# The order of GpSimd's last activation sum and the second unit's weight sums

## The edit

GpSimd's program for the attention calls the last activation sum of the first super-block ahead of the four weight sums of unit 1, in place of behind them. Both functions stay as they are, with their waits. All later super-blocks keep their order.

```diff
             w_sums(pool, ff, 0)
             x_sums(pool, ff, 0)
+            x_last_sum(pool, ff, 0)
             w_sums(pool, ff, 1)
-            x_last_sum(pool, ff, 0)
```

## The program it belongs to

```python
def _attn_ref(q, k, v, w_phi):
    def phi(x):
        proj = np.einsum('bhsd,df->bhsf', x, w_phi)
        proj = proj - np.max(np.abs(proj), axis=-1, keepdims=True)
        return np.concatenate([np.exp(proj), np.exp(-proj)], axis=-1)
    q_p, k_p = (phi(q), phi(k))
    kv = np.einsum('bhsf,bhsd->bhfd', k_p, v)
    z = np.sum(k_p, axis=2)
    num = np.einsum('bhsf,bhfd->bhsd', q_p, kv)
    den = np.einsum('bhsf,bhf->bhs', q_p, z)[..., None] + 1e-06
    return num / den            # 4 x 8 x 576 x 64

# x = the attention output as 2304 x 512
a = x @ w1                      # 512 x 1024
b = x @ w2
x = (a * b @ w3) @ w_out        # 1024 x 1024, 1024 x 512
r = np.maximum(x @ w_in, 0.0)   # 512 x 2048
return (r * r) @ w_out2         # 2048 x 512
```

## Baseline

| | before |
|---|---|
| measured time, median of 3 | 901.01 us |
| span of the profiled execution | 903.3 us |
| PE busy | 888.2 us (98%) |
| DVE busy | 580.8 us (64%) |
| ACT busy | 408.7 us (45%) |
| POOL busy | 220.2 us (24%) |
| PE in the chain of waits that ended last | 49% |
| PE waiting for ACT L983 from 190 to 300 us | 4.3 us, 1 time |
| PE waiting for DVE L1112 from 190 to 300 us | 1.8 us, 1 time |

### One profiled run, no edit

One profiled execution on the slowest core, in us unless ns is written; L12 is line 12 of the kernel. 1 busy time (PEld: TensorE's weight loads), 2 busy tenths in 40 slices (PEclk: granted clock), 3 DMA queues, 4 the chain that ended last, 5 costly groups with the idle time before them and its releaser, 6 DMA issues.

```text
span 903.3 us, 15642 instructions
## 1 busy us (share of the span) xinstructions
PE 888.2 (98%) x6068; PEld 790.6 (88%) x6068; DVE 580.8 (64%) x732; ACT 408.7 (45%) x675; POOL 220.2 (24%) x223
## 2 busy tenths in 40 slices
PE   8999999999799999999999999999999999999998
PEld 7878888787689999999999998889888988988897
DVE  5655555555576676666656688777787676666652
ACT  4544454445434344334433473444444444634333
POOL 0100000002452326232543215331161313113100
PEclk9999999999999999999999999999999999999999
DMA  7444534534331114111421243121314122141201
GB/s 233 138 134 128 163 93 141 158 106 159 94 121 62 37 52 180 48 47 48 161 73 48 70 152 128 62 79 48 140 71 155 55 65 75 48 149 61 70 24 70
DMA packets 62023, 89.19 MB, mean 99 GB/s; under 512 B 29840, under 2 KB 40464, under 8 KB 61200
## 3 DMA queue, kind: packets, MB, share of 16 engines
q1 hardware_dynamic: 61968, 88.45, 30.0%
HBM read 74.13 MB, written 14.30 MB: 98 GB/s over the span
## 4 chain that ended last, share of the span: by engine, by line
PE 49%; DVE 1%; ACT 0%; issue 0%; DVEq 0%; ACTq 0%
PE banks L884 24%; PE banks L935 22%; PE banks L913 3%; DVE wc L205 0%; DVE pg L1112 0%; DVE wprod_lo L1126 0%; DVE c L1138 0%; ACT wc L199 0%; DVE c L1103 0%; ACT stage L1023 0%; DVEq L1102 0%; ACTq L982 0%
## 5 line engine op out<-in xcount | busy, mean ns | idle before, releaser
L884 PE MATMUL banks<-xc,wc 128*128 128x384 f32 x2016 | 404.0, 337 | 5.6 <-ACT s L983 4.3
L884 PEld LDWEIGHTS banks<-xc,wc 128*128 128x128 f32 x2016 | 351.6, 188 | 31.1 <-DVE xc L258 4.7
L983 ACT COPY s<-banks 128x384 f32<-128x384 f32 x144 | 69.3, 481 | 250.2 <-PE banks L884 250.1
L174 POOL TENSOR_TENSOR w_raw<-w_raw 128x256 f32<-128x256 f32 x48 | 37.4, 780 | 450.3 <-DMA w_raw<-in_w_units 450.3
L1103 DVE TENSOR_TENSOR c<-s,banks 128x384 f32<-128x384 f32 x144 | 79.4, 552 | 103.2 <-PE banks L884 64.5
L205 DVE TENSOR_TENSOR wc<-w_raw,wc 128x1024 fp32r<-128x1024 f32 x96 | 116.1, 1217 | 18.0 <-ACT wc L199 17.8
L1112 DVE TENSOR_TENSOR pg<-c,pg 128x384 fp32r<-128x384 f32 x120 | 91.9, 770 | 53.7 <-ACT pg L990 53.3
L935 PE MATMUL banks<-wprod_hi,pg 128*128 128x512 f32 x432 | 113.2, 393 | 0.0
L935 PE MATMUL banks<-wprod_lo,pg 128*128 128x512 f32 x432 | 112.4, 393 | 0.0
L913 PE MATMUL banks<-pg,wprod_hi 128*128 128x256 f32 (+1 forms) x384 | 104.3, 338 | 1.9 <-DVE pg L1112 1.8
L990 ACT CAST pg<-c 128x384 fp32r<-128x384 f32 x120 | 61.8, 515 | 87.2 <-DVE c L1132 48.0
(11 more groups left out here) (67 smaller groups left out, 958.8 us busy)
## 6 DMA issues: line engine op xcount, KB each, us to landing
w_raw<-in_w_units SPq DMA_DIRECT2D x48, 384.0 KB, 3.6
wo_raw<-in_w_out SPq DMA_DIRECT2D x24, 512.0 KB, 3.5
w_raw<-in_w_units SPq DMA_DIRECT2D x48, 128.0 KB, 3.9
k_raw<-in_kT SPq DMA_DIRECT2D x16, 320.0 KB, 3.5
q_raw<-in_qT SPq DMA_DIRECT2D x16, 320.0 KB, 4.0
stage<-r_dram SPq DMA_DIRECT2D x32, 144.0 KB, 3.0
x_raw_dram<-stage SPq DMA_DIRECT2D x16, 288.0 KB, 3.3
x_raw<-x_raw_dram SPq DMA_DIRECT2D x3, 1536.0 KB, 6.6
```

What stands on the lines that cost most here:

```text
L884: last = pe.matmul(bank, ff.wc[u % 2][:, w, i, k * P:(k + 1) * P], x[:, a, k, :], start=(i in (P1, P2, P5) and t == 0 and k == 0), stop=(t ...
L983: act.copy(out[:, :], y_bank).then_inc(copied, 1)
```

## A guess before measuring

TensorE, busy 98% of the span, was taken as the bound, so only a gap in its work or a slower clock could give time back. 901.0 - 5.9 + 1.1 = 896.2 us, range 894.2 to 898.9 us.

## Measured

Faster: a run takes 0.54% less time than it did.

The changed kernel takes 897.03 us (median of 10 runs, 896.18 to 900.79) beside 902.54 us for the kernel before (10 runs, 899.12 to 903.99). The ratio is 0.9946, with a 95% interval of 0.993 to 0.9963. Of 902.54 us that is 4.9 us less (0.0054 x 902.54), by the interval 3.3 to 6.3. The prediction was 4.8 us less, 896.2 us from 901.0.

A forecast was written before the change was run, and what follows sets the result against it.

The forecast's parts named there:

- GpSimd's last activation sum made the gap: Ahead of P4 of unit 0: ScalarE's casts waited 4.99 us for this sum; moved ahead, TensorE's 4.26 us gap goes.
- the clock adds 1.7 us: Behind the gap, granted clock 0.64 over 2.8 us and 0.86 over 4.8 us; full clock takes 1.7 us less.
- contention takes 1.1 us back: Start of the feed-forward part: moved GpSimd sums meet VectorE's work in two places, 1.1 us lost on both together.
- The first, unit 2's weight sums beside the additions and splits of unit 0: Unit 2's sums hang on a transfer that comes no earlier, so they meet VectorE's unit 0 work; part of 1.1 us.
- The second meeting: At 228 us the last sum meets the last pairs' small divisions, behind which unit 1's load is issued; part of 1.1 us.
- the prediction's 5.9 less 1.1: Gap and clock together save 5.9 us at the start of the feed-forward part; contention at two meetings costs 1.1 us.
- a subtraction of another size in a later stretch: VectorE's L1112 took 2.20 us beside a GpSimd sum of 2.04 us, where others of its kind take about 0.55 us.

## Review

### Why the prediction was right

**The main cause.** The changed kernel takes 897.03 us beside 902.54, a ratio of 0.9946 (0.993 to 0.9963), 4.9 us less where 4.8 were forecast. It does so because TensorE no longer stands idle for 4.26 us ahead of P4, the sixth of the seven half-size products of the first unit (unit 0), and no longer works at a lowered clock behind that gap. In the first trace of the changed kernel P4 comes 11.13 us behind the first product of unit 0 in place of 15.42, and the first matmul of the second stage 17.14 us in place of 22.97. The rest of the span behind it is the same, 650.6 us in place of 651.1, and what lies ahead of unit 0 varies between executions of either order.

**That GpSimd's last activation sum made the gap.** The prediction read the chain back from P4 through ScalarE's copy, its weight cast and its two operand casts to the last activation sum, which makes P4's operand and stood behind four weight sums. That was right. With ScalarE's copy moved ahead of the casts and GpSimd's order left alone, TensorE still waited 2.80 us, for the split of P4's operand; about 1.1 us of the old gap were ScalarE's order. With the last sum moved past two of the four weight sums, the wait was 2.71 us; moved past all four, and with the weights' load in time, nothing was left.

**That the clock adds 1.7 us.** The mechanism was right, and the size was close in the trace that it was read from: the matmuls from P4 to the first of the second stage took 7.55 us at a granted clock of 0.77 before and 6.01 us at 1.00 after, 1.54 us less. The mean of 0.77 is a mixture of the clock's levels of 1.2 and 2.4 GHz; with the last sum moved halfway a stretch of 2.34 us behind the gap was at 0.50. That the idle time was the reason is shown by the kernel before with 19 useless matmuls in the gap: the clock stayed at 1.00 and the same stretch took 5.99 us. Its total, 0.9995 (0.9967 to 1.0024), could not show it, but the clocks of whole executions do: 1.000 in 2 of 30 executions before, in 6 of 10 with the gap filled, and in 7 of 9 of the changed kernel on the same chip. Their means also say that the trace was a mild case. It had 0.998, where the mean of the 30 was 0.9967 and that of the changed kernel 0.9996. The difference, 0.0029 of some 900 us, is 2.6 us, and 2.9 us on another chip (0.9960 and 0.9992); these are estimates. So 1.7 us was too little for the mean over executions, and that the total came out within 0.1 us is partly luck.

The Trainium skill, page "TensorE: Matmul & The Clock Gate", section "Part 1: The HAM clock gate", says that the array runs throttled by default and that activity releases the throttle. The traces agree: 0.77 behind the idle place, and 1.00 where it was filled.

**That contention takes 1.1 us back.** It was one sum for two meetings, and they went different ways. The first, unit 2's weight sums beside the additions and splits of unit 0, cost TensorE at most 0.2 us: from P4 on the stretch took 6.01, 6.02 and 6.18 us in three traces of the changed kernel, as against 5.99 in the kernel with the old order and a filled gap. The additions that read PSUM were not held: two of them ran wholly inside a GpSimd sum in the trace before (245.24 in 244.46 to 245.91, and 246.91 in 245.86 to 247.57) and took 0.54 us each.

The second meeting was real, and differs between executions: VectorE's addition of 128x9 elements takes 0.17 us alone, and took 1.75 and 1.18 us in the two traces in which it began while GpSimd's last sum ran. It ended with that sum each time, to 0.03 us. The store of the reciprocals and the load of unit 1's weights hang on it; the load was issued 1.84 and 1.41 us later, the weight sums that hang on it met VectorE's splits, and nothing was to spare there (with the load in time ScalarE's weight cast began 0.04 us behind the second weight sum), so TensorE waited 1.55 and 1.25 us ahead of P4. With the sum made to wait until the reciprocals were done, the addition took 0.17 us and the wait was gone. From the first product of unit 0 to the second stage the three traces of the changed kernel saved 5.83, 4.08 and 4.39 us against the one trace of the kernel before, 4.8 on the mean (14.3 / 3). So the prediction's 5.9 less 1.1 matches, but one of the two grounds for the 1.1 cost next to nothing, and the price was taken from a subtraction of another size in a later stretch: the mechanism of the second ground was right, its size was luck.

The price of that meeting could have been read before: in the trace of the kernel before, one pair of heads earlier, the same addition took 1.80 us beside one of GpSimd's first sums:

```profile
215.51 1.84 POOL L223 TENSOR_TENSOR x_raw<-x_raw 128x768 f32<-128x768 f32 x1
215.58 1.80 DVE L291 TENSOR_SCALAR stage<-stage 128x9 f32<-128x9 f32 x1 [4.34 <-DMA stage<-d_dram]
```

The Trainium skill, page "GPSIMD Engine Reference", section "Specifications", says that GpSimd shares its SBUF interfaces with VectorE and that they get in each other's way where VectorE's instruction reads two SBUF tensors or runs in a mode that uses two ports. The traces agree as to the splits, which read two SBUF tensors (two took 2.94 us beside weight sums in the changed kernel's first trace, and 1.81 without), and as to the additions with one operand in PSUM, which were not lengthened. The small addition has one SBUF input; whether it ran in such a mode no run here shows.

**What stays open.** How often the meeting happens over all executions is not known from three traces, and the kernel with it removed (0.9945, 0.9925 to 0.9965) is not to be told from the changed one (0.9946, 0.9927 to 0.9964). The savings by traces rest on one trace of the kernel before. In it the last sum began 10.55 us behind the first product of unit 0; in the two other traces in which it stood behind all four weight sums it began at 9.67 and 10.23, so the gap before may be shorter on the mean than 4.26 us. That would offset the larger share of the clock; no run separates the two.

### What to carry to other kernels

In an engine that runs its program in order, put work whose inputs are ready ahead of work that waits for a transfer, if a later stage needs it first: read for each of the two when its last input was there, not when it ran. Count a gap in TensorE with the clock behind it, here 1.5 us on 4.3 in one trace, and take the clock from many executions where it varies. And look at what the moved work now runs beside: a tiny VectorE instruction at the head of a chain of transfers can be held for all that is left of a GpSimd sum, so look in the old trace for the same instruction beside the same kind of sum.

### What the runs showed that was not expected

The length of a gap alone did not decide whether the clock fell. Behind a wait of 2.71 us (last sum halfway) the granted clock was 0.80 over the next 7.35 us; behind one of 2.80 us (copy ahead of the casts) it was 1.00 over the next 6.84 us. Both have the same matmuls ahead of the gap. Nor did the kernel decide it: over ten executions each, the clock of the whole execution ranged from 0.994 to 1.000 for the first and from 0.996 to 1.000 for the second. One trace can't tell what a gap of this length does to the clock.

The place of the first product of unit 0 in the span varied from 226.59 to 231.27 us over eight traces, with 226.59, 226.98 and 231.27 for the one changed kernel. That spread of 4.7 us is as large as the whole effect, so two traces can only be compared from a common event onward.

A VectorE instruction of 0.17 us was held for up to 1.6 us by a GpSimd instruction that started 0.1 us ahead of it. All eight traces have at least one such meeting, and the VectorE instruction ended 0.02 to 0.04 us behind the GpSimd one each time. When it started first, by 0.04 us in the second trace of the changed kernel (214.41 and 214.45), neither paid: 0.17 us for it and 1.83 for the sum.
